# Attention's q and k turned before they are split, two outputs turned together

### Which function is being tuned?

```python
def _attn_ref(q, k, v, centroids):
    q_n = q / (np.linalg.norm(q, axis=-1, keepdims=True) + 1e-06)
    k_n = k / (np.linalg.norm(k, axis=-1, keepdims=True) + 1e-06)
    c_n = centroids / (np.linalg.norm(centroids, axis=-1, keepdims=True) + 1e-06)
    q_assign = np.argmax(np.einsum('bhsd,hcd->bhsc', q_n, c_n), axis=-1)
    k_assign = np.argmax(np.einsum('bhsd,hcd->bhsc', k_n, c_n), axis=-1)
    mask = q_assign[:, :, :, None] == k_assign[:, :, None, :]
    scores = np.where(mask, scale * np.matmul(q, k.transpose(0, 1, 3, 2)), -1000000000.0)
    attn = np.exp(scores - np.max(scores, axis=-1, keepdims=True))
    attn = attn / (np.sum(attn, axis=-1, keepdims=True) + 1e-09)
    return np.matmul(attn, v)          # float32
# x = attn_out as (1536, 512); _moe_ref: logits = x @ w_gate, greedy assignment by
# sorted logits to 8 experts of capacity 192, relu(x @ w1[e]) @ w2[e];
# _moe2_ref: sum over 4 experts of p[:, e] * (relu(x @ w1[e]) @ w2[e])
```

### What was edited?

- q and k of a head are loaded side by side into one tile [128, 6, 2, 64], unsplit. Six fp32 turns take the place of twelve fp32r ones; ScalarE copies them out as fp32 in two pieces (4 and 2 tiles), scaling the q half by a per-partition factor. GpSimd then splits the turned tiles (for the first head VectorE makes the high part).
- Six part transfers a head (khhT twice, qcT, kcT, and both halves of qT) take the place of four. The first head's q parts are issued by ScalarE.
- Cluster products are fp32 of the unsplit tile, six instead of twelve, against centroids laid out block-diagonally; VectorE no longer adds a high and a low sum, and reads the products from PSUM.
- An output's halves are added before turning: ScalarE copies the far half of PSUM to the other 64 partitions, VectorE adds the near half out of PSUM. The sums of batch 0 and batch 1 of one head share a tile, so both are turned by three products of 144 columns instead of six of 72. The last head stays unpaired.
- The orders of all engines are changed to fit, and the opening's filler products too.

```diff
--- before.py
+++ after.py
@@ -47,7 +47,8 @@
...
-        cenT = sb("cenT", [P, H, 2, C], F32R, att)
-        qkv = [[sb(f"raw_{n}{i}", [P, TPB, D], F32, att) for i in range(2)] for n in "qkv"]
-        q_rows = [sb(f"q_rows{i}", [P, TPB, 2, D], F32R, att) for i in range(2)]
-        k_rows = [sb(f"k_rows{i}", [P, TPB, 2, D], F32R, att) for i in range(2)]
+        cen_qk = sb("cen_qk", [P, H, 2, C], F32, att)
+        qk_scale = sb("qk_scale", [P, 1], F32, att)
+        raw_qk = [sb(f"raw_qk{i}", [P, TPB, 2, D], F32, att) for i in range(2)]
+        raw_v = [sb(f"raw_v{i}", [P, TPB, D], F32, att) for i in range(2)]
         v_rows = [sb(f"v_rows{i}", [P, TPB, 2, D], F32R, att) for i in range(2)]
-        kqT = [sb(f"kqT{i}", [P, 2 * S], F32R, att) for i in range(2)]
-        kT = [t[:, 0:S] for t in kqT]
...
+        qkT = [sb(f"qkT{i}", [P, S], F32, att) for i in range(2)]
+        qkT_hi = [sb(f"qkT_hi{i}", [P, S], F32R, att) for i in range(2)]
+        qkT_lo = [sb(f"qkT_lo{i}", [P, S], F32R, att) for i in range(2)]
+        qT = [sb(f"qT{i}", [P, S], F32R, att) for i in range(2)]
         khhT = [sb(f"khhT{i}", [P, S], F32R, att) for i in range(2)]
         qcT = [sb(f"qcT{i}", [D + C, S], F32R, att) for i in range(2)]
...
+
+            def parts(at):
+
+                if not live(at):
+                    return
+                n, h, b = at
+                hi, lo = qkT_hi[b], qkT_lo[b]
+                if isinstance(n, int) and n == 0:
+                    sp.wait_ge(first_hi, 2)
+                else:
+                    sp.wait_ge(qk_split, 2 * n + 2)
                 for a in range(2):
                     sp.dma_start(khhT[b][a * D:(a + 1) * D, :].bitcast(F32),
-                                 kT[b][0:D, :].bitcast(F32)).then_inc(parts_in[b], 16)
-                sp.dma_start(kcT[b][0:D, :].bitcast(F32), kT[b][D:P, :].bitcast(F32)).then_inc(parts_in[b], 16)
-
-            def query_part(h, b):
-
-                sp.wait_ge(tr_copied, 4 * (2 * h + b) + 4)
...
+            def turn(h, b):
+
+                later, after = near(h, b, 2), near(h, b + 1, 2)
+                opening = is_second(later[0])
+                if not opening:
+                    load_head(after)
+                parts(later)
+                if opening:
+                    load_head(after)
+
+            parts(near(0, 0, 0))
...
-            def split_head(h, b):
-
-                n = 2 * h + b
-                pool.wait_ge(qkv_in[b], 48 * h + 16)
-                rq, rk, rv = (qkv[j][b] for j in range(3))
-                ones_q = spread(ones_t[:, 0:TPB], 2, [P, TPB, D])
-                at_least(pool, tr_full, 3 * (n - 1))
-
-                g.tensor_tensor(k_rows[b][:, :, 0, :], rk[:], ones_q, ALU.mult).then_inc(pool_hi, 1)
-                pool.wait_ge(pool_hi, 3 * n - 2)
-                g.tensor_tensor(k_rows[b][:, :, 1, :], rk[:], k_rows[b][:, :, 0, :].bitcast(F32),
-                                ALU.subtract).then_inc(rows_split, 1)
-                g.tensor_tensor(q_rows[b][:, :, 0, :], rq[:], ones_q, ALU.mult).then_inc(pool_hi, 1)
-                pool.wait_ge(pool_hi, 3 * n - 1)
-                g.tensor_tensor(q_rows[b][:, :, 1, :], rq[:], q_rows[b][:, :, 0, :].bitcast(F32),
-                                ALU.subtract).then_inc(rows_split, 1)
+            def low_piece(at, c):
+
+                n, h, b = at
+                cs = tr_columns(c)
+                at_least(pool, pool_hi, 2 * n + c - 1)
+                at_least(pool, parts_in[b], 96 * h)
+                g.tensor_tensor(qkT_lo[b][:, cs], qkT[b][:, cs], qkT_hi[b][:, cs].bitcast(F32),
+                                ALU.subtract).then_inc(qk_split, 1)
+
+            def hi_piece(at, c):
+
+                n, h, b = at
+                cs = tr_columns(c)
+                tiles = [P, TR_TILES[c], P]
+                pool.wait_ge(tr_copied, 2 * n + c + 1)
+                at_least(pool, parts_in[b], 96 * h)
+                g.tensor_tensor(qkT_hi[b][:, cs].rearrange("p (a m) -> p a m", m=P),
+                                qkT[b][:, cs].rearrange("p (a m) -> p a m", m=P),
+                                spread(ones_t[:, 0:TR_TILES[c]], 2, tiles), ALU.mult).then_inc(pool_hi, 1)
+
+            def split_values(at):
+
+                n, h, b = at
+                pool.wait_ge(v_in[b], 16 * (h + 1))
                 at_least(pool, pv_full, 2 * (n - 1))
-                g.tensor_tensor(v_rows[b][:, :, 0, :], rv[:], ones_q, ALU.mult).then_inc(pool_hi, 1)
-                pool.wait_ge(pool_hi, 3 * n)
-                g.tensor_tensor(v_rows[b][:, :, 1, :], rv[:], v_rows[b][:, :, 0, :].bitcast(F32),
-                                ALU.subtract).then_inc(rows_split, 1)
-
...
+            def turn(h, b):
+                now, later = near(h, b, 0), near(h, b, 2)
+                ahead = live(later) and not is_second(later[0])
+                if ahead:
+                    hi_piece(later, 0)
+                    low_piece(later, 0)
+                    hi_piece(later, 1)
+                    low_piece(later, 1)
+                    split_values(later)
+
...
-            act.wait_ge(first_in[1], 16)
-            s.copy(q_rows[0][:, :, 0, :], qkv[0][0][:]).then_inc(first_hi, 1)
 
             def copy_tr(at, c):
                 if not live(at):
                     return
                 n, h, b = at
-                src = tr_bank(n, c)
-                act.wait_ge(tr_full, 3 * n + c + 1)
+                act.wait_ge(tr_full, 2 * n + c + 1)
                 if c == 0:
-                    at_least(act, s_full, TPB * (n - 1))
-                    s.copy(kqT[b][:, 0:4 * P], src).then_inc(tr_copied, 1)
-                elif c == 1:
-                    s.copy(kqT[b][:, 4 * P:6 * P], src[:, 0:2 * P]).then_inc(tr_copied, 1)
-                    s.mul(kqT[b][:, 6 * P:8 * P], src[:, 2 * P:4 * P], SCALE).then_inc(tr_copied, 1)
-                else:
-                    s.mul(kqT[b][:, 8 * P:12 * P], src, SCALE).then_inc(tr_copied, 1)
+                    at_least(act, cl_full, n - 1)
+                    at_least(act, qk_split, 2 * n - 2)
+                s.activation(qkT[b][:, tr_columns(c)], tr_bank(n, c)[:, 0:TR_TILES[c] * P], ACT.Identity,
+                             scale=qk_scale[:]).then_inc(tr_copied, 1)
...
             def take_oT(at, u):
                 if not live(at):
                     return
-                U = 2 * at[0] + u
+                n, h, b = at
+                U = 2 * n + u
                 act.wait_ge(pv_full, U + 1)
-                at_least(act, bt_full, U)
-                s.copy(oT[:], ps_o[:, 0:HC]).then_inc(oT_done, 1)
+                if is_last(at):
+                    if b == 1:
+                        act.wait_ge(bt_full, PAIRS + u + 1)
+                    s.copy(oT[u][:], ps_o[:, 0:HC]).then_inc(oT_done, 1)
+                else:
+                    at_least(act, o_summed, U - 1)
+                    s.copy(oT_far[u][b * D:(b + 1) * D, :], ps_o[(1 - b) * D:(2 - b) * D, 0:HC]).then_inc(oT_done, 1)
 
             def turn(h, b):
...
-            def cluster_sums(at):
+            def own_hits(at):
...
-                dve.wait_ge(cl_full, at[0] + 1)
-                v_.tensor_reduce(cl[:], ps, AX.X, ALU.add).then_inc(cl_summed, 1)
-
-            def own_cluster(at):
+                m = at[0]
+                ps = cl_bank(m)[:, 0:2 * TPB * C].rearrange("p (t c) -> p t c", c=C)
+                dve.wait_ge(cl_full, m + 1)
+                v_.tensor_reduce(best_c[:], ps, AX.X, ALU.max).then_inc(oh_step, 1)
+                dve.wait_ge(oh_step, 4 * m + 1)
+                v_.tensor_tensor(hit_c[:], ps, spread(best_c[:], 2, shape), ALU.is_equal).then_inc(oh_step, 1)
+                dve.wait_ge(oh_step, 4 * m + 2)
...
+            def halves_sum(at, u):
+                if not live(at) or is_last(at):
+                    return
+                n, h, b = at
+                rows_b = slice(b * D, (b + 1) * D)
+                dve.wait_ge(oT_done, 2 * n + u + 1)
+                at_least(dve, bt_full, 2 * h + u - 1)
+                v_.tensor_tensor(oT_pair[u][rows_b, :], ps_o[rows_b, 0:HC], oT_far[u][rows_b, :],
+                                 ALU.add).then_inc(o_summed, 1)
+
+            def pair_out(at, u):
+                if not live(at) or is_last(at) or at[2] == 0:
                     return
                 n, h, b = at
                 dve.wait_ge(x_step, 2 * n + 2)
-                dve.wait_ge(bt_full, 2 * n + u + 1)
+                dve.wait_ge(bt_full, 2 * h + u + 1)
+                us = slice(u * HALF, (u + 1) * HALF)
+                v_.tensor_tensor(X[:].rearrange("p (b t) x -> p t b x", b=B)[:, us, :, bass.ds(h * XC, XC)],
+                                 ps_m[:, 0:HALF * B * XC].rearrange("p (j b c) -> p j b c", b=B, c=XC),
+                                 spread(rden[:, :, us].rearrange("p b j -> p j b"), 3, [P, HALF, B, XC]),
...
                 max_tile(soon, 1)
+                if opening:
```

(229 more changed lines are left out.)

208 lines of the change are left out of this document (97 added, 111 removed).

### Where does the old version spend its time?

One profiled execution on the slowest core, in us unless ns is written; L12 is line 12 of the kernel. 1 busy time (PEld: TensorE's weight loads), 2 busy tenths in 40 slices (PEclk: granted clock), 3 DMA queues, 4 the chain that ended last, 5 costly groups with the idle time before them and its releaser, 6 DMA issues.

```text
span 1014.8 us, 18284 instructions
## 1 busy us (share of the span) xinstructions
PE 997.9 (98%) x6650; PEld 920.8 (91%) x6650; DVE 610.4 (60%) x1355; ACT 445.0 (44%) x862; POOL 425.1 (42%) x349
## 2 busy tenths in 40 slices
PE   8999999999999999999999999999999999999997
PEld 7889999999988999999999889999889998899996
DVE  6788888888867455556044445554486554455543
ACT  6888888888830111113342323323343323333220
POOL 4423233232201111112456757556567765575552
PEclk9999999999999999999999999999999999999999
DMA  5232323223155555556722121121222321221201
GB/s 138 78 78 71 84 72 85 78 79 83 31 126 183 184 182 182 182 182 202 249 81 84 42 84 66 60 84 55 71 63 83 125 83 42 83 73 53 83 1 63
DMA packets 87313, 99.63 MB, mean 98 GB/s; under 512 B 18096, under 2 KB 57040, under 8 KB 87248
## 3 DMA queue, kind: packets, MB, share of 16 engines
q1 hardware_dynamic: 84960, 92.38, 30.1%
q0 software_dynamic: 2288, 6.36, 1.9%
HBM read 79.81 MB, written 6.32 MB: 85 GB/s over the span
## 4 chain that ended last, share of the span: by engine, by line
PE 93%; DVE 2%; ACT 2%; POOL 1%; issue 1%; DMA 0%; POOLq 0%; DVEq 0%
PE ps_y L1569 10%; PE ps_y L1570 10%; PE ps_y L1568 10%; PE ps_h L1595 8%; PE ps_y L1610 8%; PE ps_h L1570 7%; PE ps_h L1568 7%; PE ps_h L1569 7%; PE ps_t L1449 6%; PE ps_s L1436 4%; PE ps_o L1463 3%; PE ps_o L1464 3%; PE ps_s L1437 3%; PE ps_m L1483 2%; PE ps_m L1410 2%; PE ps_m L1396 1%
## 5 line engine op out<-in xcount | busy, mean ns | idle before, releaser
L625 POOL TENSOR_TENSOR w_lo<-w_sum,w_hi 128x1792 fp32r<-128x1792 f32 x32 | 129.8, 4078 | 62.3 <-ACT w_hi L830 62.3
L1570 PE MATMUL ps_y<-b_lo,h_hi 128*128 128x512 f32 x384 | 149.7, 390 | 0.0
L1569 PE MATMUL ps_y<-b_hi,h_lo 128*128 128x512 f32 x384 | 149.7, 390 | 0.0
L1568 PE MATMUL ps_y<-b_hi,h_hi 128*128 128x512 f32 x384 | 149.4, 389 | 0.0
L1358 DVE SCALAR_TENSOR_TENSOR Y<-ps_y,ids_all,Y 128x512 f32<-128x512 f32 x84 | 63.0, 750 | 134.9 <-PE ps_y L1570 134.9
L1568 PE MATMUL ps_h<-x_hi,w_hi 128*128 128x384 f32 x384 | 128.6, 335 | 0.0
L1570 PE MATMUL ps_h<-x_lo,w_hi 128*128 128x384 f32 x384 | 128.5, 335 | 0.0
L1569 PE MATMUL ps_h<-x_hi,w_lo 128*128 128x384 f32 x384 | 128.4, 334 | 0.0
L631 POOL TENSOR_TENSOR b_lo<-b_raw,b_hi 128x2048 fp32r<-128x2048 f32 x16 | 74.0, 4627 | 116.0 <-ACT b_hi L837 116.0
L1009 DVE TENSOR_TENSOR p_lo<-ps_t,p_hi 128x384 fp32r<-128x384 f32 x192 | 100.0, 548 | 27.1 <-ACT p_hi L750 25.6
L1000 DVE TENSOR_REDUCE neg_max<-ps_s 128x1 f32<-128x768 f32 x96 | 91.3, 951 | 14.1 <-PE ps_s L1437 13.6
(11 more groups left out here) (241 smaller groups left out, 2217.3 us busy)
## 6 DMA issues: line engine op xcount, KB each, us to landing
w_sum<-in_moe_w_dram SPq DMA_DIRECT2D x64, 256.0 KB, 3.2
b_raw<-in_moe_w_dram SPq DMA_DIRECT2D x16, 1024.0 KB, 5.2
raw_a<-in_moe_w_dram SPq DMA_DIRECT2D x8, 1024.0 KB, 5.5
raw_b<-in_moe_w_dram SPq DMA_DIRECT2D x8, 1024.0 KB, 8.0
odd_a<-in_moe_w_dram SPq DMA_DIRECT2D x8, 1024.0 KB, 6.8
odd_b<-in_moe_w_dram SPq DMA_DIRECT2D x8, 1024.0 KB, 7.8
khhT<-kqT SPq DMA_DIRECT2D x32, 192.0 KB, 3.2
raw_k<-in_k_dram SPq DMA_DIRECT2D x16, 192.0 KB, 2.4
```

The lines of the kernel that those rows point to most:

```text
L625: g.tensor_tensor(w_lo[t][:], w_sum[t][:, 1:8], w_hi[t][:].bitcast(F32), ALU.subtract).then_inc(wlo_done[t], 1)
L1568: t_.matmul(dst, w_hi, x_hi, start=first, stop=False)
L1569: t_.matmul(dst, w_lo, x_hi, start=False, stop=False)
L1570: return t_.matmul(dst, w_hi, x_lo, start=False, stop=last)
```

### How fast was the old version?

| | us |
|---|---|
| time, median of 3 runs | 1015.41 (1015.39 to 1015.49) |
| the profiled execution's own time | 1016.57 |
| its span | 1014.8 |
| TensorE (PE) busy | 997.9 |
| TensorE weight loads (PEld) busy | 920.8 |
| VectorE (DVE) busy | 610.4 |
| ScalarE (ACT) busy | 445.0 |
| GpSimd (POOL) busy | 425.1 |

### Faster or slower?

Run time went up by 0.75%.

| | before | after |
|---|---|---|
| time, median | 1016.26 us (7 runs) | 1024.9 us (7 runs, 1019.88 to 1025.86) |
| profiled execution, its span | 1016.57, 1014.8 us | 1021.64, 1019.8 us |
| mean granted clock of the profiled execution | 0.998 | 0.996 |
| TensorE busy | 997.9 us | 990.5 us |
| VectorE busy | 610.4 us | 622.1 us |

The change makes the kernel slower: 1.0075 times the time of before, 95% interval 1.0056 to 1.0094. The profiled execution is one of the quicker ones; in five of the seven executions the mean granted clock was 0.989 to 0.992 and the time 1024 to 1026 us.

A forecast was written before the change was run, and what follows sets the result against it. TensorE was taken to bound the attention stage, with VectorE filling up to 94%. About 1.5 us a head, 24 us over 16 heads, less about 5 us taken back: 1015.4 - 24 + 5 = 996 us, between 989 and 1007.

The forecast's parts named there:

- as many splits as before: GpSimd in the attention stage: it was to do the same number of splits of q and k, with no cost given.
- 5 us taken back: Whole kernel: about 5 us returned for VectorE's waits, the opening and the unpaired last head, against the 24 us saved.
- TensorE's saving: TensorE in the attention: turns, cluster products and output products together save about 1.5 us a head, 24 us over 16 heads.
- turning q and k: TensorE, each head: twelve split tiles at 141 ns, 1.7 us, become six fp32 tiles at 152 ns, 0.9 us.
- the cluster products: TensorE, each head: twelve at 121 ns, 1.45 us, become six fp32 ones at about 130 ns, 0.8 us.
- the output products: TensorE, each head: six of 72 columns, 0.84 us, become three of 144 at an estimated 250 ns, 0.75 us.
- VectorE's waits: VectorE in the attention: the next output's values wait for the second addition; part of the about 5 us taken back.
- 94% full: VectorE in each head: its 14.4 us become about 14.8 of a period near 15.7 us.
- TensorE bounded the attention: Attention stage, 120 to 225 us: TensorE busy 104.85 of 105 us, so savings there shorten it until ScalarE or VectorE fills.
- the additions: VectorE, each head: two additions of an output's halves, 384 elements a partition from PSUM, some 0.55 us each.
- The rival: Attention heads: late transfers and VectorE's added work cost 2.2 us against 1.5 saved, giving 1026 us; chance of slower 0.09.
- Its other half: VectorE's added work, counted with late transfers in the 2.2 us more that each head waits; no separate size given.

### Why was the prediction wrong?

The prediction was 996 us, faster; the kernel went from 1016.3 to 1024.9 us. The changed kernel is slower than the one before because of one stall, some 10 us by the medians. Of the 29 us between forecast and measurement the other 19 are a gain that never came: the head's turn, which was to fall by more than a microsecond, fell by 0.08 us.

**Main cause of the slowdown: a stall in one turn and the clock that it lost.** VectorE's one-off block of eight small instructions stands between two turns (a turn is the work from one head to the next). The change moved GpSimd's splits of q and k behind the turning, into the time of that block. Four of its instructions then ended only when GpSimd's did, the block took 3.81 us instead of 1.85, TensorE idled 3.6 us behind it, and the granted clock fell to 0.5 for 6.8 us. With the block alone moved to the opening the kernel took 1015.2 us, 9.7 us less; with GpSimd alone made to wait for the block, 1017.6 us. The prediction looked only at the steady turns and at averages; it took GpSimd as doing "as many splits as before" and did not ask when.

What the stall cost is known in part. The one turn took 22.2 us, and 16.5 with the block moved, 5.7 us less; the profiled spans differ by 4.5 us. For the rest of the 9.7 there is the mean clock alone, 0.989 to 0.992 in most of the changed kernel's executions against 0.998 to 1.000 with the block moved; a mean clock lower by 0.007 costs at most 0.007 of 1020 us, 7 us, an estimate. But with VectorE's additions narrowed to 64 columns the stall stayed, and the mean clock was 0.993 to 0.997 all the same. No execution at 0.989 to 0.992 was traced, so where that clock was lost stays open.

**Why the gain did not come: TensorE saved less than forecast, and VectorE's time ate it.** The prediction said that a turn would fall by 1.5 us, less at most 0.3 of new waits (24 us over 16 heads, 5 us taken back). It fell from 17.16 to 17.08 us. Two terms failed.
- TensorE's saving. It was read as a group's busy time over its count, but matmuls of different groups overlap, so those shares add up to more than the time. From a group's start to the start of what follows it, on average from 100 to 253 us, the work of a head fell like this: turning q and k from 1.05 to 0.77 us, not from 1.7 to 0.9; the cluster products from 1.31 to 1.31 us, because each fp32 product is recorded as two instructions and six of them take as long as twelve fp32r ones of the same width; the output products from 1.46 to 0.70 us, where 0.84 to 0.75 was forecast, since the same count had read them as half their cost. In all about 1.0 us and not 1.5. These are rough: the same three products took 0.59 to 0.83 us depending on what stands beside them in the order.
- VectorE's waits. "94% full" was taken as room. VectorE's work came to 93.17 us of 105, from 14.4 to 15.2 us a turn and not to 14.8 (the prediction's own terms, 14.4 less 0.55 and 1.1 more, give 14.95; the rest is `den`, a small instruction that now meets GpSimd's in every second turn and takes 0.80 us instead of 0.16, less 0.15 for cheaper X rows). And a part of each turn is dense: from 194.8 to 206.2 us VectorE works almost without a gap, and TensorE is kept waiting behind it. With 64 of 384 columns added, the turn fell to 16.72 us; with outputs unpaired and no additions, to 16.73 us, TensorE busy 104.48 of 105. Pairing saved TensorE about 0.55 us a head against the unpaired outputs and cost the turn 0.35. In both runs `den` no longer met GpSimd, so what the additions cost without that is not told apart; TensorE's wait behind `den` was 0.3 us in every second turn.

**What held.** TensorE bounded the attention before; the additions took 0.55 us each as priced; and the change without the pairing does shorten the turn, by 0.43 us, to 16.73. With unpaired outputs and the block in the opening the kernel took 1009.4 us, 0.7% under the one before: there was a gain of 7 us, a third of the one forecast, and the pairing and the stall hid it.

**The rival** that was named, transfers landing after the scores want them, did not come: TensorE never waited for a part transfer in the steady turns, though they took 2.9 to 4.2 us each and DMA's share rose from 0.30 to 0.45. Its other half, VectorE's added work, did, and took about what TensorE saved, not more.

**The opening and the end** are not where the sum failed. The third one-hot turn came 2.1 us later, but the fourth 0.7 us earlier, as the kernel before had its own stall between them: GpSimd set constants for the routing's search ahead of a split, and TensorE waited.
```profile
50.09 0.54 PE L1396 MATMUL ps_m<-ident_r,k_rows 128*128 128x128 f32 x4 [1.68 <-POOL k_rows L545]
```
Half clock for 3.4 us followed. The changed kernel sets those constants at 273.5 us, and the stall is gone; no run changed this alone. From the sixteenth one-hot turn to the first count of the routing it took 1.3 us more.

### What carries over to other kernels?

When work moves in time on an engine off the path, look for what it will now run beside, above all one-off code between the steady turns; a stall there is paid once as idle time and again as clock. Price matmuls by start to start within the order, averaged over several turns, not by a group's busy time over its count, and check how many instructions the trace records for one product. Work given to an engine that is 84% busy is free only where its gaps are; read the densest stretch of a turn, not the average.

### What did the runs show of the hardware?

- A small VectorE instruction can last until GpSimd's that runs beside it ends. In the changed kernel's steady turns `den`, a tensor-scalar instruction on 6 elements a partition, took 0.80 us in every second turn and 0.16 to 0.17 us in the others. The timeline shows what ran beside a slow one:
```profile
185.69 0.90 POOL L596 TENSOR_TENSOR v_rows<-raw_v,ones_t 128x384 fp32r<-128x384 f32 x1 [6.62 <-PE ps_o L1535]
...
185.82 0.80 DVE L1052 TENSOR_SCALAR den<-row_sum 128x6 f32<-128x6 f32 x1
```
  The two end at 186.59 and 186.62 us. In the block above it hit a tensor-scalar operation (0.52 us), two casts (0.52 and 0.59) and a two-input product out of SBUF (1.10), but not the reduction, which kept its 0.19 us beside GpSimd's split. Once GpSimd waited, the first three took 0.17, 0.19 and 0.19 us and the product 0.21. The Trainium skill, "SBUF — State Buffer", section "Who interferes with whom", has it that VectorE's copies, casts and tensor-scalar operations in their two-port modes share a port pair with GpSimd, held for the whole instruction by whoever comes first, that its operations with two SBUF inputs contend with a GpSimd instruction that reads SBUF, and that reductions never contend. This trace agrees, 0.52 against 0.17 us for one instruction.
- The half clock does not follow from the length of the idle time alone. In the changed kernel the clock fell within an idle time of 3.6 us and stayed at 0.5 for 6.8 us; with the outputs unpaired it was 3.2 us and 10.2 us. With GpSimd held, 1.6 us of idle time had none behind it, but in the kernel before 1.68 us were followed by 3.4 us at 0.5. What decides between the last two stays open.
